# The first key blocks of a mixing stage computed side by side in four banks, with filler products ahead of them

### What does this kernel compute?

```python
x_prev = np.concatenate([np.zeros((B, 1, D)), x[:, :-1, :]], axis=1)
xk = mu_k * x + (1.0 - mu_k) * x_prev
xr = mu_r * x + (1.0 - mu_r) * x_prev
k = np.maximum(xk @ w_k, 0.0)          # 512 -> 1024
v = k * k @ w_v                        # 1024 -> 512
r = 1.0 / (1.0 + np.exp(-(xr @ w_r)))  # 512 -> 512
return r * v
```

### What does the change do?

PE's first chunk is written out by itself, ahead of the loop. In it, key blocks 0 to 3 have a bank each (two halves of `bank_a`, the second halves of `bank_t` and `bank_b`), and the loop over slices is the outer one: slice 0 of all four blocks, then slice 1, and so on. Blocks 4 to 7 go on as before in the two halves of `bank_a`. Behind `first_chunk`'s products come nine products of 512 columns whose result nobody reads. ACT's two splits of the gate weights (`wr_hi`) move from before the Relu of blocks 3 and 4 to behind the Relu and the high part of turns 4 and 5.

```diff
+        AHEAD = 4
+
+        def k_bank(first, f):
+            return (bank_a[:, 0, :], bank_a[:, 1, :], bank_t[:, 1, :], bank_b[:, 1, :])[f if first and f < AHEAD else f % 2][:, 0:CT]
...
             def chunk(c, first, last):
                 for f in range(FK + 1):
-                    if first and 3 <= f < 3 + WR_PIECES:
-                        if f == 3:
-                            act.wait_ge(wr_in, 16)
-                            for n in range(W1_PIECES):
-                                act.wait_ge(w_split[n], E + 1)
-                        nc.scalar.activation(wr_hi[:, piece(f - 3)], wr_raw[:, piece(f - 3)], ACT.Copy).then_inc(wr_hi_set, 1)
...
-                        nc.scalar.activation(relu[:, f % 2, :], bank_a[:, f % 2, 0:CT], ACT.Relu).then_inc(k_relu, 1)
+                        nc.scalar.activation(relu[:, f % 2, :], k_bank(first, f), ACT.Relu).then_inc(k_relu, 1)
                     if f >= 1:
                         act.wait_ge(k_sq, c * FK + f)
                         nc.scalar.activation(kk_hi[:, f - 1, :], kk[:, (f - 1) % 4, :], ACT.Copy).then_inc(k_hi_set, 1)
+                    if first and 4 <= f < 4 + WR_PIECES:
+                        if f == 4:
+                            act.wait_ge(wr_in, 16)
+                            for n in range(W1_PIECES):
+                                act.wait_ge(w_split[n], E + 1)
+                        nc.scalar.activation(wr_hi[:, piece(f - 4)], wr_raw[:, piece(f - 4)], ACT.Copy).then_inc(wr_hi_set, 1)
...
-            def keep_busy(times):
+            def keep_busy(times, bank=bank_t[:, 1, :]):
 
                 for n in range(times):
-                    mm(bank_t[:, 1, :], w_hi[0][:, 0:P], w_hi[0][:, 0:512], start=True, stop=True)
+                    mm(bank, w_hi[0][:, 0:P], w_hi[0][:, 0:512], start=True, stop=True)
...
-            def chunk(c, last_chunk):
-                for f in range(FK):
+            def chunk(c, first, last_chunk):
+
+                def k_part(f, d):
+                    return three(k_bank(first, f), [wk_cols(w, d, f) for w in (w_hi[0], w_lo[0])],
+                                 [x[:, d, :] for x in (x_hi, x_lo)], d == 0, d == DK - 1)
+
+                if first:
+                    for d in range(DK):
+                        pe.wait_ge(w_split[d], E + 1)
+                        pe.wait_ge(mix_lo_set, d + 1)
+                        if d == 0:
+                            pe.wait_ge(y_t_set, DK - 1)
+                        for f in range(AHEAD):
+                            last = k_part(f, d)
+                            if d == DK - 1:
+                                last.then_inc(k_done, 1)
+                for f in range(AHEAD if first else 0, FK):
                     if f >= 2:
-                        pe.wait_ge(k_relu, c * FK + f - 1)
+                        pe.wait_ge(k_relu, c * FK + (f - 3 if first and f < AHEAD + 2 else f - 1))
                     for d in range(DK):
                         if f == 0:
-                            pe.wait_ge(w_split[d], E + 1)
                             pe.wait_ge(mix_lo_set, c * 2 * DK + d + 1)
-                        last = three(bank_a[:, f % 2, 0:CT], [wk_cols(w, d, f) for w in (w_hi[0], w_lo[0])],
-                                     [x[:, d, :] for x in (x_hi, x_lo)], d == 0, d == DK - 1)
+                        last = k_part(f, d)
                     last.then_inc(k_done, 1)
...
                 pe.sem_inc(y_turned, CH)
+                pe.wait_ge(first_set, DK)
+                pe.wait_ge(w_split[0], E + 1)
+                keep_busy(9, bank_b[:, 1, :])
 
             first_chunk()
-            with pe.Fori(0, CHUNKS - 1) as c:
-                chunk(c, False)
-            chunk(CHUNKS - 1, True)
+            chunk(0, True, False)
+            with pe.Fori(1, CHUNKS - 1) as c:
+                chunk(c, False, False)
+            chunk(CHUNKS - 1, False, True)
```

### What does the profiler show before the change?

The page is one execution under the profiler, slowest core; times in us unless marked ns, Lnnn a source line. Parts: engine busy times, 40 slices in busy tenths (PEclk is TensorE's granted clock), DMA queues, the critical chain, the costliest instruction groups (busy, mean ns, idle before and its releaser), DMA issues.

```text
span 540.8 us, 9119 instructions
## 1 busy us (share of the span) xinstructions
PE 512.7 (95%) x2898; PEld 432.9 (80%) x2899; DVE 333.0 (62%) x644; ACT 258.1 (48%) x546; POOL 140.8 (26%) x199
## 2 busy tenths in 40 slices
PE   8799999996679999999999899989999999999997
PEld 7588888884568888888888688759889989988985
DVE  3377777765838156547292883755469449539691
ACT  3476666653026254738274764557362352442410
POOL 7137001601222221212221221212243233324400
PEclk9799999998689999999999999997999999999999
DMA  9977646773018238375674895211002101200101
GB/s 167 252 170 191 153 100 161 245 264 120 1 60 284 105 95 308 123 269 182 206 243 165 279 311 227 67 70 61 0 1 74 42 0 31 85 0 1 61 0 58
DMA packets 71859, 70.72 MB, mean 131 GB/s; under 512 B 51008, under 2 KB 51024, under 8 KB 71824
## 3 DMA queue, kind: packets, MB, share of 16 engines
q1 hardware_dynamic: 66016, 54.80, 34.2%
q0 software_dynamic: 3824, 12.35, 6.5%
q10 hardware_dynamic: 1984, 3.15, 1.8%
HBM read 58.74 MB, written 11.54 MB: 130 GB/s over the span
## 4 chain that ended last, share of the span: by engine, by line
PE 87%; DVE 4%; issue 3%; DMA 2%; SPq 2%; ACT 1%; DVEq 0%; ACTq 0%; POOLq 0%
PE bank_a L1615 10%; PE bank_a L1617 9%; PE bank_a L1616 9%; PE bank_c L1615 7%; PE bank_c L1617 7%; PE bank_c L1616 7%; PE bank_b L1617 4%; PE bank_b L1616 4%; PE bank_b L1615 4%; PE bank_b L1467 4%; PE bank_c L1481 4%; PE bank_c L1480 3%; PE bank_b L1655 3%; PE bank_t L1457 3%; PE bank_t L1420 2%
## 5 line engine op out<-in xcount | busy, mean ns | idle before, releaser
L1263 DVE TENSOR_TENSOR w_lo<-mix_w,w_hi 128x1024 fp32r<-128x1024 f32 x64 | 75.3, 1218 | 1.5 <-ACT w_hi L862 1.5
L862 ACT ACTIVATE w_hi<-mix_w 128x1024 fp32r<-128x1024 f32 x64 | 65.0, 1056 | 11.9 <-issue 11.9
L782 ACT ACTIVATE region<-region,neg_max 128x256 f32<-128x256 f32 (+1 forms) x96 | 46.3, 483 | 33.6 <-DVE neg_max L1030 33.6
L1615 PE MATMUL bank_a<-w_hi,xe_hi 128*128 128x512 f32 x128 | 52.1, 407 | 2.1 <-issue 2.1
L1615 PE MATMUL bank_c<-w_hi,hid_hi 128*128 128x512 f32 x128 | 52.8, 412 | 0.0
L1054 DVE COPY region<-bank_b 128x512 f32<-128x512 f32 (+1 forms) x48 | 30.9, 645 | 32.7 <-PE bank_b L1467 30.9
L1617 PE MATMUL bank_a<-w_hi,xe_lo 128*128 128x512 f32 x128 | 50.7, 396 | 0.0
L1616 PE MATMUL bank_a<-w_lo,xe_hi 128*128 128x512 f32 x128 | 50.4, 394 | 0.0
L1617 PE MATMUL bank_c<-w_hi,hid_lo 128*128 128x512 f32 x128 | 50.1, 391 | 0.0
L1616 PE MATMUL bank_c<-w_lo,hid_hi 128*128 128x512 f32 x128 | 49.9, 390 | 0.0
L1615 PE MATMUL bank_a<-x_hi,w_hi 128*128 128x384 f32 x128 | 45.1, 352 | 2.6 <-DVE x_lo L1348 2.6
(11 more groups left out here) (296 smaller groups left out, 1217.6 us busy)
## 6 DMA issues: line engine op xcount, KB each, us to landing
mix_w<-in_moe_w SPq DMA_DIRECT2D x64, 512.0 KB, 5.7
region<-in_q SPq DMA_DIRECT2D x16, 192.0 KB, 3.6
region<-in_k SPq DMA_DIRECT2D x16, 192.0 KB, 4.3
region<-in_v SPq DMA_DIRECT2D x16, 192.0 KB, 2.9
x_rows<-x_tok POOLq DMA_DIRECT2D x4, 768.0 KB, 4.9
out<-region SPq DMA_DIRECT2D x12, 256.0 KB, 2.1
region<-y_tokens ACTq DMA_DIRECT2D x9, 256.0 KB, 2.8
mix_w<-in_moe_w_k SPq DMA_DIRECT2D x4, 512.0 KB, 4.6
```

The source lines that it names most:

```text
L782: nc.scalar.activation(src, src, ACT.Exp, bias=neg_max[:, c:c + 1], scale=-1.0, accum_out=row_sum[:, c:c + 1]).then_inc(probs_ready, 1)
L862: nc.scalar.activation(w_hi[s][:, piece(n)], raw[:, piece(n)], ACT.Copy).then_inc(w_hi_split, 1)
L1263: tt(w_lo[s][:, piece(n)], raw[:, piece(n)], w_hi[s][:, piece(n)], ALU.subtract).then_inc(w_split[n], 1)
L1615: mm(out, lhs[0], rhs[0], start=first, stop=False)
```

### How fast was the old version?

| what | value |
|---|---|
| measured time, median of 3 | 542.38 us |
| the profiled execution: its own time, its span | 542.48 us, 540.8 us |
| PE busy | 512.7 us (95%) |
| PE's share of the chain that ended last | 87% |
| granted TensorE clock, mean over the span | 0.972 |
| PE waits for DVE `x_lo` from 340 us to the end | 2.6 us, 2 times |

### What did the forecast say?

PE was taken to bound the mixing stage; key products ending at 379.8 us instead of 383.66 us save about 3.8 us, less small waits 3.7 us net, giving 538.7 us, range 537.5 to 540.6 us.

### Faster or slower?

Change in run time: -0.31%.

The changed kernel took 541.85 us (median of 20 runs) against 543.84 us for the kernel before (20 runs beside it): a ratio of 0.9969, 95% interval 0.9956 to 0.9982. That is 1.7 us less (the two medians alone would give 2.0 us, which lies in the interval too), where 3.7 us had been forecast. The time lies above the forecast range of 537.5 to 540.6 us. Since the kernel before, too, took 1.46 us more in these 20 runs than in the three runs that the forecast started from, the savings are what is compared from here on.

The account below looks back on a forecast made before the run.

Parts of the forecast that it names:

- The direction and the mechanism on PE: First chunk's key products: no idle PE, full clock, ending at 379.8 us instead of 383.66 us, about 3.8 us saved.
- the seam: Stretch between last expert tile and first chunk: PE idle 360.58 to 362.74 us, then clock at 0.50 until 370.32 us.
- the time behind the first chunk would not change: After the first chunk: nothing changes, except that the first chunk's code is written out.
- the clock needs the fillers: Before the key products: nine fillers, 2.1 us, fill the idle 2.16 us; with PE active throughout, the clock stays full.
- the term for the gate weights' split: Before the first chunk's gate: split of 1.05 us and DVE's low part needed by 379.8 us, just in time or 0.2 us late.
- ACT's burst: First chunk on ACT: four blocks arrive at once behind the next chunk's three load issues, causing small new waits.
- one sum for both halves: First chunk, banks and fillers together: about 3.8 us saved, 3.7 us net after small waits.
- The strongest other side: First chunk: clock falls for 6 us as before, ACT's burst delays gate another 1 us; about 542.5 us, no separate chance.

### Why was the prediction wrong in its size?

**The main cause.** The change saved 1.79 us in the trace (0.9969 of the time before, about 1.7 us) and not 3.7 us, because PE now stands idle for 1.57 us before the first chunk's gate products and for another 0.40 us before key block 6. Both waits go back to ACT, which issues the next chunk's three loads between the high part of the first square and the third Relu. With only the load issues moved behind the last Relu both waits were gone, and the kernel took 0.9931 of the time before (95% interval 0.9908 to 0.9955, just below the 0.9956 to 0.9982 of the change itself), 3.90 us less in the trace: the saving that had been forecast.

**The direction and the mechanism on PE: right.** The forecast said that the seam lost time to an idle PE and a halved clock, and that both would be cured. The fillers took 2.55 us in the trace, where 2.1 us had been put down for them, but this cost nothing: the first key product had to wait for the first low part in any case, and began 6.27 us behind the start of the stretch, against 6.21 us before. The granted clock stayed 1.00 where it had been 0.50. The key products ended 23.49 us into the stretch instead of 26.93 us, 3.44 us earlier where 3.8 us was forecast; the 0.40 us wait for a Relu, for which the forecast had no term, is about the difference. (The forecast counted to the start of the last Relu, 383.66 us, where the last product ended at 383.46 us, and put 0.178 us for a product where the trace shows 0.173 us; the two nearly cancel.) Less the 1.57 us gap and 0.08 us more in the gate's own products, that makes the 1.79 us. That the time behind the first chunk would not change was right too: 148.95 us from the second chunk's first turned tokens to the end, before and after.

**That the clock needs the fillers: right.** With the four banks and no fillers PE was idle for 2.36 us, and about 1 us after it resumed the clock fell: 0.51 in the next window of 2 us. The Trainium skill, page "TensorE: Matmul & The Clock Gate", Part 1, says that "the default state is throttled, and activity releases the throttle"; by that rule, the trace agrees, 1.00 with the fillers and 0.51 without them.

**The step that failed: the term for the gate weights' split.** The forecast said that the split of the gate weights (the high part by ACT, then the low part by DVE) would come "just in time, or 0.2 us late" for the gate. It came 1.57 us late. The forecast did name the three load issues as a cause of new waits, but the only price it gave for ACT's burst was these 0 to 0.2 us. The run with only the issues moved shows what was missing. There PE goes from the key products to the gate without a gap, and the split is done 0.14 us before PE needs it: just in time, as the forecast said, but only without the issues. With the issues in their place the end of the split lies 2.12 us further behind the first Relu (11.58 us in place of 9.46 us). Two shares make this up, to 0.02 us:

- 1.58 us before the third Relu. The Relu stands behind the three issues, which took 1.90 us, where they had taken 1.28 us in the kernel before; the longest single issue was 1.03 us against 0.45 us.
- 0.56 us on DVE. The second low part of the gate weights took 1.84 us instead of 1.21 us, beside one of POOL's squares that had started 0.09 us before it. How much this share would cost without the first is not shown.

In the kernel before the same issues cost nothing: they ran while ACT waited for PE's third block anyway (it was idle 1.18 us before that Relu), and the split was done 0.87 us before the gate. The change made that block early, and so turned free issues into a wait on the path.

The Trainium skill, page "GPSIMD Engine Reference", section 1 "Specifications", says that the way of GpSimd (POOL in the profile) to SBUF is shared with VectorE (DVE), with contention for DVE instructions "with two SBUF inputs". DVE's low part of the gate weights (`wr_lo`) has two such inputs; by that rule, the traces agree. In the three kernels in which a POOL square started 0.09 us before the second `wr_lo` (the change, the change without fillers, the change where the gate doesn't wait), `wr_lo` took 1.84 to 1.85 us. In the three in which `wr_lo` started first (the kernel before, the fillers alone, the loads issued later) it took 1.21 us, and the POOL square took 1.14 to 1.85 us where most squares of the kernel take 0.83 us. No run took POOL's work away alone, so this share is read from traces, not isolated.

**What the forecast did not see: the two halves need each other.** The forecast gave one sum for both halves and did not say what either would bring alone. In the traces, the four banks alone made the stretch 0.51 us longer (35.83 us; about as long as before if the load issues had not been 0.57 us longer in that execution), and the fillers alone made it 0.50 us shorter (34.82 us); together they gave 1.79 us. With fillers and two banks, the clock was full, but block 2 stood 1.34 us for the first Relu, which stands behind the mixing of all eight slices in ACT's program. With four banks and no fillers, the slow clock delayed block 0, and ACT's train and the gate's wait of 1.54 us moved back with it.

**The strongest other side came by half.** It was that the clock falls all the same and that ACT's burst delays the gate by 1 us, with no time saved. The clock did not fall. The burst did delay the gate, by 1.57 us, with the time left at 1.7 us less. So the forecast had the right wait in view and gave it the smaller of its two prices; its chance of 0.78 for over 0.5% faster was too high, as the change brought 0.3%.

### What carries over to other kernels?

When an engine's work is pulled forward, list what the other engines did in the wait that vanishes: load issues, splits and copies that cost nothing there become part of the chain, and are best moved behind the last thing that the fast engine needs (here moving the three load issues was worth another 2.1 us, more than the 1.8 us of the change itself). Price a burst by the longest chain through all engines, and with what instructions take when they run side by side, not with their times from a relaxed stretch. And a slow clock can hide a wait for another engine, so curing the clock alone may bring little.

### What did the runs show of the hardware?

The granted clock fell to about 0.5 after PE had been idle for 2.36 us and had run five products at full rate (the four banks without fillers), and after an idle time of 2.16 us, three products and a second idle time of 0.41 us (the kernel before). It stayed at 1.00 with the fillers alone, through three idle times of 0.40 us between groups of three products and one of 1.17 us behind them, and with the whole change through the idle time of 1.40 us before the gate. (All these are the idle times that the profile gives in brackets.)

The issue of one load of 256 KB on ACT's queue took 0.34 to 0.45 us in the kernel before, but the longest took 1.03 us after the change, 1.46 us where the gate doesn't wait and 1.60 us in the run without fillers. With the issues moved behind the last Relu, and with the fillers alone, they were short again (0.45 us at most). Why one issue is long in those three kernels stays open; no run isolated it.

Of two instructions on DVE and POOL that run side by side, the one that started second was the longer: DVE's 128x1024 subtraction took 1.84 us when it started 0.09 us behind a POOL square and 1.21 us when it started 0.04 us before one, and that square took 1.85 us, where most squares take 0.83 us.
